# A fused attention and two-MLP kernel: when two transfers are issued, how twelve matmuls are shared out, and where two subtractions stand

**Profiler page.** How to read it: one execution, slowest core, us unless ns; L and a number is a source line. 1 busy time by engine, 2 the same in 40 slices (tenths; PEclk the granted TensorE clock), 3 DMA queues, 4 the chain that set the end, 5 groups by cost and what they waited for, 6 DMA issues and landing times.

```text
span 640.4 us, 11236 instructions
## 1 busy us (share of the span) xinstructions
PE 622.3 (97%) x3269; PEld 532.3 (83%) x3269; DVE 454.8 (71%) x780; ACT 346.1 (54%) x698; POOL 443.4 (69%) x475
## 2 busy tenths in 40 slices
PE   7899999999999999999999999999999999999998
PEld 4589898898989987888878888788888888888876
DVE  3899989898899965565546766754665578778660
ACT  2889898898988973333334433343332244452341
POOL 3898789798898895666666767756665876867000
PEclk9999999999999999999999999999999999999999
DMA  8755555655555604233223333332230000000001
GB/s 351 272 166 144 156 142 154 175 141 161 137 163 145 219 15 124 83 86 101 93 96 98 98 98 98 99 99 97 85 96 17 1 1 17 33 24 11 34 33 50
DMA packets 26665, 67.47 MB, mean 105 GB/s; under 512 B 4240, under 2 KB 9360, under 8 KB 26640
## 3 DMA queue, kind: packets, MB, share of 16 engines
q1 hardware_dynamic: 24912, 64.02, 33.0%
q10 hardware_dynamic: 1728, 3.15, 1.3%
HBM read 46.51 MB, written 4.72 MB: 80 GB/s over the span
## 4 chain that ended last, share of the span: by engine, by line
PE 60%; POOL 16%; issue 9%; DMA 6%; DVE 5%; SPq 1%; ACT 1%; POOLq 1%; DVEq 0%; ACTq 0%
PE banks L648 7%; PE banks L649 7%; PE banks L650 7%; PE banks L663 6%; PE banks L664 6%; PE banks L665 6%; POOL probs L1506 4%; DMA q_parts<-k_low 3%; POOL k_low L1440 3%; PE banks L633 2%; PE banks L785 2%; PE banks L784 2%; PE banks L786 2%; PE banks L755 2%; PE banks L754 2%
## 5 line engine op out<-in xcount | busy, mean ns | idle before, releaser
L1130 DVE TENSOR_TENSOR probs_tl<-banks,probs_th 128x384 fp32r<-128x384 f32 x192 | 100.7, 548 | 13.8 <-ACT probs_th L903 12.1
L1506 POOL TENSOR_SCALAR probs<-probs,row_inv 128x768 f32<-128x768 f32 x96 | 87.6, 914 | 26.9 <-DVE row_inv L1124 26.7
L892 ACT ACTIVATE probs<-banks,neg_max 128x768 f32<-128x768 f32 x96 | 88.0, 917 | 10.1 <-DVE neg_max L1110 9.7
L1110 DVE TENSOR_REDUCE neg_max<-banks 128x1 f32<-128x768 f32 x96 | 90.8, 947 | 0.2 <-PE banks L605 0.2
L903 ACT CAST probs_th<-banks 128x384 fp32r<-128x384 f32 x192 | 82.9, 486 | 13.3 <-PE banks L618 12.8
L1104 DVE TENSOR_TENSOR gl<-gate,gh 128x512 fp32r<-128x512 f32 x48 | 39.8, 829 | 61.3 <-ACT gh L877 61.3
L1484 POOL TENSOR_SCALAR downh<-gelu_raw 128x512 fp32r<-128x512 f32 x48 | 31.9, 665 | 73.7 <-PE banks L665 73.7
L618 PE MATMUL banks<-ident,probs 128*128 128x128 f32 x576 | 79.6, 273 | 1.8 <-POOL probs L1506 1.4
L1486 POOL TENSOR_TENSOR downl<-gelu_raw,downh 128x512 fp32r<-128x512 f32 x48 | 77.1, 1607 | 4.0
L648 PE MATMUL banks<-xh,uph 128*128 (+1 forms) x192 | 75.0, 391 | 0.9 <-POOL upl L1476 0.9
L663 PE MATMUL banks<-gh,downh 128*128 128x512 f32 x192 | 74.9, 390 | 0.5 <-POOL downl L1486 0.5
(11 more groups left out here) (166 smaller groups left out, 1391.8 us busy)
## 6 DMA issues: line engine op xcount, KB each, us to landing
gelu_raw<-w_gelu SPq DMA_DIRECT2D x48, 512.0 KB, 3.4
pair_t<-lots SPq DMA_DIRECT2D x8, 768.0 KB, 9.7
kq_raw<-kq SPq DMA_DIRECT2D x14, 384.0 KB, 3.6
ln_raw<-w_ln SPq DMA_DIRECT2D x8, 512.0 KB, 4.3
v_raw<-v_r SPq DMA_DIRECT2D x16, 192.0 KB, 2.4
out<-gelu_raw ACTq DMA_DIRECT2D x12, 256.0 KB, 2.0
q_parts<-k_high SPq DMA_DIRECT2D x14, 192.0 KB, 2.5
q_high<-k_high SPq DMA_DIRECT2D x14, 192.0 KB, 2.9
```

The source lines that it names most:

```text
L892: nc.scalar.activation(probs[:, n % NP, :].rearrange("p (c t) -> p c t", c=2), score_banks(it, n), ACT.Exp, bias=neg_max[:, n % NP:n % NP ...
L1110: nc.vector.tensor_reduce(out=neg_max[:, col], in_=score_banks(it, n), op=ALU.max, axis=mybir.AxisListType.XY, negate=True).then_inc(max_d ...
L1130: nc.vector.tensor_tensor(probs_tl[half % 2][at], pt_bank(n, c).rearrange("p (t s) -> p t s", t=CH), probs_th[half % 2][at].bitcast(F32), ...
L1506: nc.gpsimd.tensor_scalar(tile, tile, row_inv[:, n % NP:n % NP + 1], 1.0, ALU.mult, ALU.mult).then_inc(norm_done, 1)
```

**Timings so far.**

| what | value |
|---|---|
| time, median of 3 runs (lowest to highest) | 641.35 us (641.26 to 641.8) |
| the profiled execution's own time; its span | 642.17 us; 640.4 us |
| PE, DVE, ACT, POOL busy over the span | 97%, 71%, 54%, 69% |
| PE, DVE, ACT, POOL busy from 60 to 220 us (attention, sum of five windows of 32 us) | 154.96, 146.01, 142.53, 137.01 us of 160 |
| granted TensorE clock | full in every slice |
| starts of the turning matmuls (L618) in consecutive PE steps | 117.58, 119.64, 121.73, 124.99, 127.42 us |
| PE waits of L633 for probs_tl | 5.0 us in 6 waits, longest 1.0 us |
| SP's waits of L397 for the q_parts<-k_low move | 20.6 us in 14 waits, longest 1.6 us |
| ACT writes second_head in the same turn (L916) | 115.80 to 116.28 us |
| DVE ends the instruction before that turn's second x_sum (L1136) | 121.54 us |
| in the MLP, POOL's upl (L1476) starts and lasts; next downh starts | 296.92, 1.48 us; 300.01 us |
| POOL's idle before that downh, for PE L665 | 1.61 us |

**Reference program.**

```python
# attention, per head (the clusters of q and k give the mask)
mask = q_assign[:, :, :, None] == k_assign[:, :, None, :]
scores = np.where(mask, scale * np.matmul(q, k.transpose(0, 1, 3, 2)), -1000000000.0)
attn = np.exp(scores - np.max(scores, axis=-1, keepdims=True))
attn = attn / (np.sum(attn, axis=-1, keepdims=True) + 1e-09)
attn_out = np.matmul(attn, v)
x = attn_out.transpose(0, 2, 1, 3).reshape(B * S, H * D)
# first MLP
h = x @ w_in
x = (h * (1.0 / (1.0 + np.exp(-1.702 * h)))) @ w_out
# second MLP: softmax-gated, layer norm, product
...
```

**Patch.** place_head of a turn's first head issues the second half's two transfers itself, before it waits for low_moved, where place_turn issued them after place_head; the 12 matmuls of a half head are shared out 3, 4, 5 in place of 4, 4, 4; POOL's two x_low of the last turn stand behind two more turns (eight units) of weight splits.

```diff
-            def place_head(it, j):
+            def place_head(it, j, sums=False):
...
                 move(k_high[j][high, :], k_high[j][low, :], qk_ready[j])
+                if sums:
+                    move_second(it - 2, 1)
                 sp.wait_ge(low_moved[j], it * 16)
                 for x, rows in enumerate((q_high[j], k_low[j])):
                     cluster_rows(rows[D:AUG, :], x)
...
-                place_head(it, 0)
-                if not first:
-                    move_second(it - 2, 1)
+                place_head(it, 0, sums=not first)
                 load_v(it, 0)
...
-            HEAD_SPLIT = (0, 4, 8, 12)
+            HEAD_SPLIT = (0, 3, 7, 12)
...
             split_turn(0, start=2)
+            with pool.Fori(1, 3) as it:
+                split_turn(it)
             for half in range(2):
                 x_low(ITS - 1, half)
 
             pool.sem_inc(xl_done, H)
-            with pool.Fori(1, NBL * FF // RAW) as it:
+            with pool.Fori(3, NBL * FF // RAW) as it:
                 split_turn(it)
```

**Estimate beforehand.** TensorE was taken to set attention's pace, stopped once in each of six turns: 6 x 1.56 = 9.4 us at most, counted as 8 us, split and late x_low adding nothing. Forecast 633.3 us, range 631.0 to 637.5 us.

**After the run.** Faster: a run takes 0.55% less time than it did.

| | before | after |
|---|---|---|
| median (runs) | 641.31 us (6) | 637.87 us (6) |
| lowest to highest | 640.77 to 642.54 us | 637.4 to 639.21 us |
| ratio after to before | | 0.9945, 95% interval 0.9932 to 0.9958 |

The change made the kernel faster by 3.4 us, where 8 us were forecast; 637.87 us lies above the range.

The account below looks back on a forecast made before the run.

Parts of the forecast that it names:

- The late transfers were the stop of each turn: Attention, six turns: DVE's second x_sum waits for the second half's transfers, 7.3 us in all; TensorE loses 1.56 us each.
- The early issue delays nothing: SP's queue in attention: the two transfer issues, after the k_high move, fit SP's idle time before the mask rows at 118.92 us.
- The feared rival: Attention: transfers delay the mask rows, 2 us of new waiting in six turns, 645 us; chance of slower 0.04.
- The split 3, 4, 5: Attention half heads: first part gets 0.17 us more time for probs_tl; worth little with the wait gone, adds no work.
- The discount for DVE and ACT: Attention: gain counted as 8 us, not 9.4 us at most, because DVE is then some 97% busy with little slack.
- The late x_low nets nothing: POOL: 2.63 us leaves the front of TensorE's 0.93 us wait; about 1 us of waiting returns eight units later.

**Why the prediction was partly right and missed the time.**

The time fell by 3.4 us because the earlier transfers alone save 7.8 us and the split 3, 4, 5 takes back 3.8 us of that; the rest, about 0.5 us, falls to the late x_low, within runs whose ranges overlap.

- **The late transfers were the stop of each turn: right.** It was said that DVE stands at its second x_sum in six turns, 7.3 us in all, until the transfers have landed, and that TensorE loses 1.56 us in each. With the transfers issued earlier and nothing else changed the kernel took 633.55 us against 641.39, 7.8 us less, and no x_sum waited. The forecast for this part was 8 us.
- **The early issue delays nothing: right.** The feared rival, mask rows coming late for the next turn's scores, did not happen: they are issued 2.28 us after the k_high move, against 2.27 before, since SP only filled its idle time.
- **The split 3, 4, 5: this step failed, and it is the main cause of the miss.** The prediction said that sharing out the 12 matmuls of a half head as 3, 4, 5 in place of 4, 4, 4 "is worth little, and it adds no work". It looked at the first part alone, which gets 0.17 us more time for probs_tl, and not at the step behind the last part; so the split stood in the sum at nothing. With the split put back to 4, 4, 4 the changed kernel took 634.08 us; with 3, 4, 5 it takes 637.87: the split costs 3.8 us. It adds no work but moves a deadline. Behind the last part ACT copies the half head, casts a tile and does its exp, in its fixed order, and TensorE's scores after the next turning need that exp. In one turn compared, ACT had the exp done 2.64 us after the turning behind the last part, with either split. TensorE's own work from that turning to these scores is 2.63 us with 4, 4, 4 and 2.45 us with 3, 4, 5, and it waits 0.06 us for the exp with the first and 0.25 us with the second. Over the whole span the weight loads of the scores wait for the exp 0.8 us in 3 waits with 4, 4, 4 and 3.9 us in 16 with 3, 4, 5, in a list that has the larger waits only. With all such pieces a turn takes 25.08 us with 4, 4, 4 and 25.60 us with 3, 4, 5.
- **The discount for DVE and ACT: about right in size, but not for its reason.** The gain was put at 8 us in place of 6 x 1.56 = 9.4 us because DVE would be 97% busy. With the split put back to 4, 4, 4 DVE was busy for 153.19 of the 160 us from 60 to 220 us (96%), and yet TensorE's waits of L633 for DVE's probs_tl, 5.0 us before, were gone. The sum itself was too high: TensorE's starts in the kernel before give 1.57 us for four of the six stops but 1.2 us for the first and the last, 8.7 us in all. With the transfers alone moved, 0.13 to 0.14 us is left at each of the six places, where the scores start 0.05 us after ACT's row sum ends. 8.7 - 0.8 = 7.9 us, and 7.8 us were measured.
- **The late x_low nets nothing: right within what can be told.** POOL's two x_low of the last turn were put behind eight more units of weight splits. TensorE's 0.93 us wait for the split weights upl went, and one of 1.31 us came eight units later, where POOL's slack of about 1.3 us was less than the 2.36 us that the two x_low take. The medians with and without it are 634.08 and 633.55 us, with ranges that overlap.

With the split as the one line changed, the kernel took 641.83 us against 641.39, which is no difference that shows. So the split's cost is hidden while the transfers hold the turn: TensorE and DVE are held up earlier, and DVE then waits 4.8 us for the transfers in place of 7.3.

The Trainium skill, page "PSUM — Partial Sum Buffer", section "Engine vs sequencer instructions", says that ScalarE's queue is strictly first in, first out. The trace agrees, in this timeline of DVE and ACT in the kernel after:

```profile
115.70 0.56 DVE L1136 TENSOR_TENSOR x_sums<-x_sums,xh  x1
...
117.68 0.90 ACT L892 ACTIVATE probs<-banks,neg_max 128x768 f32<-128x768 f32 x1 [0.39 <-DVE neg_max L1110]
...
118.57 0.50 ACT L921 CAST xh<-x_sums  x1
```

The sum that the cast needs was done at 116.26 us (115.70 + 0.56), yet ACT stood idle for 0.39 us until the maximum for the exp before it had come, and cast only after that exp.

**What to carry to other kernels.**

Sharing out a fixed amount of work differently over steps costs nothing in busy time, but it moves every deadline in the loop: for each part, ask who starts when it ends, how long that engine's fixed order takes, and when TensorE needs the result. A wait that is removed shows the next one only then, so try the parts of a change alone and together: here one part did nothing alone and cost 3.8 us beside the other. Where an issuing engine waits for a transfer, issues that are ready may fit into that wait; here two of them did, and nothing behind them came later.

**What the runs showed of the hardware that was not expected.**

- The waits that remain in a turn after the change (0.88 us of 25.60 us, in pieces of under 0.3 us) are in no list of TensorE's matmuls, which read 98% busy: the row of a turning lasts 0.81 us, while the scores behind it start after 0.57 us when nothing holds them. The starts of one recurring matmul showed them, and the waits of the weight loads named what they were for: ACT's exp, 3.9 us in 16 waits.
- A DVE subtraction takes longer when it starts beside a POOL subtraction. It took 0.69 us with POOL idle and 1.38 us beside the late x_low, in this timeline of POOL and DVE in the kernel after:

```profile
271.22 0.69 DVE L1175 TENSOR_TENSOR ln_low<-ln_raw,ln_h  x1
...
282.09 0.69 DVE L1175 TENSOR_TENSOR ln_low<-ln_raw,ln_h  x1
...
291.18 2.36 POOL L1462 TENSOR_TENSOR xl<-x_sums,xh 128x384 fp32r<-128x384 f32 x2
292.71 1.38 DVE L1175 TENSOR_TENSOR ln_low<-ln_raw,ln_h  x1
```

It ends at 294.09 us, 0.55 us after the two x_low end (291.18 + 2.36 = 293.54). The late place is not what brings this about: the kernel before has such a subtraction too, behind the early x_low and beside upl, in its timeline:

```profile
254.40 1.45 POOL L1476 TENSOR_TENSOR upl<-gelu_raw,uph 128x512 fp32r<-128x512 f32 x1
254.75 1.64 DVE L1175 TENSOR_TENSOR ln_low<-ln_raw,ln_h  x1
```

This one ends at 256.39 us, 0.54 us after upl ends (255.85). The last of them in the kernel after, 1.66 us long, ends 0.55 us after its upl. The Trainium skill, page "SBUF — State Buffer", section "SBUF: two separate sides", says that a DVE operation with two inputs in SBUF and a GpSimd operation that reads SBUF exclude each other for the whole instruction. These rows agree with that, and no run here was made to test it.
